# Experts 2 to 4 of an expert layer after attention: the first product of 768 tokens from seven block products in place of eight

### What is the reference?

```python
p = domain_probs / (domain_probs.sum(-1, keepdims=True) + 1e-09)
out = np.zeros((N, D), dtype=np.float32)          # N 2304, D 512
for e in range(E):                                # E 4, F 1024
    h = np.maximum(x @ w1[e], 0.0)
    out += p[:, e:e + 1] * (h @ w2[e])
```

### What does the change do?

The first expert is worked as before. For experts 2 to 4 two rounds become one wide step of 768 tokens. For the first product the 512 rows of w1, its 1024 columns and the 768 tokens are each cut in two; the four blocks of w1 and of x are combined into seven operands each (three raw, four sums), and seven block products take the place of eight. A hidden tile is then put together out of products that are added in PSUM and copies of products that are added by VectorE in `snap`. The second product of the expert keeps its matmuls. x is stored to DRAM during attention, and each wide step loads its 768 tokens in two lots into the one buffer `xs`; the sum over experts is stored to DRAM tile by tile, and loaded again into three tiles `acc`. The second product of a wide step has six tiles of tokens and two banks.

The diff, cut to the constants, the transfers, and what ScalarE, VectorE and TensorE do in a wide step:

```diff
+M1, M5, M2, M6, M3, M7, M4 = range(7)
+WIDE = 2 * GROUP
+WIDES = NTOK // WIDE
+WIDE_TILES = WIDE // P
+LATER = (NEXP - 1) * WIDES
+QUADS = FT // 2
+HALF_K = KT // 2
+WCOLS = QUADS * HALF_K * P
+XCOLS = HALF_K * GROUP
+
+W_RAW, W_SUMS = [(M1, 0), (M2, 1), (M4, 3)], [M5, M7, M6, M3]
+X_RAW, X_SUMS = [(M1, 0), (M2, 2), (M3, 3)], [M5, M7, M6, M4]
+BLOCK_NAMES = ("11", "12", "21", "22")
+F_ORDER = [f for q in range(QUADS) for f in (q, q + QUADS)]
...
+        quad_banks = [[bank[0], bank[1], bank[3]], [bank[4], bank[6], bank[7]]]
+        y_later = [bank[2], bank[5]]
...
+        def later(s):
+            return 1 + s // WIDES, s % WIDES
+
+        def quads_beside(r):
+
+            return range(QUADS // 2 * (r - BESIDE), QUADS // 2 * (r - BESIDE + 1)) if r < BESIDE + 2 else ()
+
+        def new_quads(s):
+
+            e, g = later(s)
+            return range(QUADS) if g == WIDES - 1 and e + 1 < NEXP else ()
...
+            def load_x(s, k):
+
+                if s == 0 and k == 0:
+                    sp.wait_ge(x_kept, 16 * BATCH)
+                    sp.wait_ge(h_ready[FT - 1], ROUNDS)
+                n = s * HALF_K + k
+                if n > 0:
+                    sp.wait_ge(xc_lo_done, 7 * (n - 1) + len(X_RAW))
+                g = later(s)[1]
+                src = x_dram.rearrange("p (h k c) -> p h k c", h=2, k=HALF_K)[:, :, k, g * WIDE:(g + 1) * WIDE]
+                sp.dma_start(xs[:, :].rearrange("p (h c) -> p h c", h=2), src).then_inc(xs_in, 16)
+
+            def store_first(r, t):
+                at = (r * TILES + t) * P
+                sp.wait_ge(acc_done[t], r + 1)
+                sp.dma_start(acc_dram[at:at + P, :], acc[t][:, :]).then_inc(acc_kept[t], 16)
+
+            def acc_uses(s, t):
+
+                return GROUPS + s * 2 + t // TILES
+
+            def load_acc(s, t):
+                at = later(s)[1] * WIDE + t * P
+                sp.wait_ge(acc_kept[t % TILES], 16 * acc_uses(s, t))
+                sp.dma_start(acc[t % TILES][:, :], acc_dram[at:at + P, :]).then_inc(acc_in[t % TILES], 16)
+
+            def store_acc(s, t):
+                e, g = later(s)
+                at = g * WIDE + t * P
+                sp.wait_ge(acc_later[t % 2], s * TILES + t // 2 + 1)
+                sp.dma_start((out if e == NEXP - 1 else acc_dram)[at:at + P, :], acc[t % TILES][:, :])\
+                  .then_inc(acc_kept[t % TILES], 16)
+
...
+            for s in range(LATER):
+                e, g = later(s)
+                if g == 0:
+                    for f in range(FT):
+                        for c in tile_chunks(e, "w2", f):
+                            load_chunk(c)
+                for t in range(TILES):
+                    load_acc(s, t)
+                if s + 1 < LATER:
+                    load_x(s + 1, 0)
+                for q in new_quads(s)[:1]:
+                    for c in quad_chunks(e + 1, q):
+                        load_chunk(c)
+                for t in range(WIDE_TILES):
+                    store_acc(s, t)
+                    if t + TILES < WIDE_TILES:
+                        load_acc(s, t + TILES)
+                    if t == 0 and s + 1 < LATER:
+                        load_x(s + 1, 1)
+                    for q in new_quads(s)[t:t + 1] if t > 0 else ():
+                        for c in quad_chunks(e + 1, q):
+                            load_chunk(c)
+            for t in range(TILES):
+                sp.wait_ge(acc_kept[t], 16 * acc_uses(LATER, t))
...
+            def quad_hi(e, q):
+
+                n = (e - 1) * QUADS + q
+                need(act, m_done[M4], ((e - 1) * WIDES - 1) * QUADS + q + 1)
+                for i, at in W_RAW:
+                    c = quad_chunks(e, q)[at]
+                    act.wait_ge(stage_in[at], (c // STAGES + 1) * 16)
+                    act.activation(wc_hi[:, wc_cols(i, q)], stage[at][:, :], ACT.Copy).then_inc(wc_hi_done, 1)
+                for m, i in enumerate(W_SUMS):
+                    act.wait_ge(w_sum_done, len(W_SUMS) * n + m + 1)
+                    act.activation(wc_hi[:, wc_cols(i, q)], w_sum(i), ACT.Copy).then_inc(wc_hi_done, 1)
+
+            def x_hi(s, k):
+                n = s * HALF_K + k
+                if s == 0:
+                    act.wait_ge(h_ready[FT - 1], ROUNDS)
+                else:
+                    act.wait_ge(m_done[M4], s * QUADS)
+                act.wait_ge(xs_in, 16 * (n + 1))
+                for i, at in X_RAW:
+                    act.activation(xc_hi[:, xc_cols(i, k)], x_block(at), ACT.Copy).then_inc(xc_hi_done, 1)
+                for m, i in enumerate(X_SUMS):
+                    act.wait_ge(x_sum_done, len(X_SUMS) * n + m + 1)
+                    act.activation(xc_hi[:, xc_cols(i, k)], x_sum(i), ACT.Copy).then_inc(xc_hi_done, 1)
+
+            def keep_m(n, name, src, ready, done):
+
+                act.wait_ge(ready, n + 1)
+                act.activation(snap[:, hidden_cols(name, n % QUADS)], src[:, 0:GROUP], ACT.Copy).then_inc(done, 1)
+
+            def block_hi(n, name):
+                cols = hidden_cols(name, n % QUADS)
+                if name == "21":
+                    act.wait_ge(m_done[M4], n + 1)
+                    src = quad_banks[n % 2][0][:, 0:GROUP]
+                else:
+                    act.wait_ge(c_done[name], n + 1)
+                    src = snap[:, cols]
+                act.activation(hs_hi[:, cols], src, ACT.Relu).then_inc(hs_hi_done[name], 1)
 
...
+            for k in range(HALF_K):
+                x_hi(0, k)
+            for s in range(LATER):
+                e, g = later(s)
+                for q in range(QUADS):
+                    n = s * QUADS + q
+                    a_bank, _, c_bank = quad_banks[n % 2]
+                    keep_m(n, "11", a_bank, m_done[M1], m1_kept)
+                    if q > 0:
+                        block_hi(n - 1, "22")
+                        block_hi(n - 1, "21")
+                    keep_m(n, "22", c_bank, m_done[M5], m5_kept)
+                    block_hi(n, "11")
+                    keep_m(n, "12", a_bank, m_done[M6], u2_kept)
+                    block_hi(n, "12")
+                    if g == 0:
+                        for f in (2 * q, 2 * q + 1):
+                            for c in tile_chunks(e, "w2", f):
+                                weights_hi(c)
+                block_hi(n, "22")
+                block_hi(n, "21")
+                if s + 1 < LATER:
+                    for k in range(HALF_K):
+                        x_hi(s + 1, k)
+                for q in new_quads(s):
+                    quad_hi(e + 1, q)
 
...
+            def quad_sums(e, q):
+                a11, a12, a21, a22 = [stage[at][:, :] for at in range(STAGES)]
+                n = ((e - 1) * QUADS + q) * len(W_SUMS)
+
+                need(dve, wc_sums_split, ((e - 1) * QUADS + q) * (len(W_SUMS) - 1))
+                for c in quad_chunks(e, q):
+                    dve.wait_ge(stage_in[c % STAGES], (c // STAGES + 1) * 16)
+                dve.tensor_tensor(w_sum(M5), a21, a22, ALU.add).then_inc(w_sum_done, 1)
+                dve.tensor_tensor(w_sum(M7), a11, a21, ALU.subtract).then_inc(w_sum_done, 1)
+                dve.wait_ge(w_sum_done, n + 1)
+                dve.tensor_tensor(w_sum(M6), w_sum(M5), a11, ALU.subtract).then_inc(w_sum_done, 1)
+                dve.wait_ge(w_sum_done, n + 3)
+                dve.tensor_tensor(w_sum(M3), a12, w_sum(M6), ALU.subtract).then_inc(w_sum_done, 1)
+
+            def quad_lo(e, q):
+                n = ((e - 1) * QUADS + q) * 7
+                srcs = [(i, stage[at][:, :], stage_free[at]) for i, at in W_RAW]
+
+                srcs += [(i, w_sum(i), stage_free[2] if i == W_SUMS[0] else wc_sums_split) for i in W_SUMS]
+                for m, (i, src, done) in enumerate(srcs):
+                    dve.wait_ge(wc_hi_done, n + m + 1)
+                    cols = wc_cols(i, q)
+                    dve.tensor_tensor(wc_lo[:, cols], src, wc_hi[:, cols].bitcast(F32), ALU.subtract).then_inc(done, 1)
+
+            def x_make_sums(s, k):
+                b11, b12, b21, b22 = [x_block(at) for at in range(4)]
+                n = s * HALF_K + k
+                dve.wait_ge(xs_in, 16 * (n + 1))
+                if s == 0:
+                    dve.wait_ge(h_ready[FT - 1], ROUNDS)
+                need(dve, xc_lo_done, n * 7)
+                n *= len(X_SUMS)
+                dve.tensor_tensor(x_sum(M5), b12, b11, ALU.subtract).then_inc(x_sum_done, 1)
+                dve.tensor_tensor(x_sum(M7), b22, b12, ALU.subtract).then_inc(x_sum_done, 1)
+                dve.wait_ge(x_sum_done, n + 1)
+                dve.tensor_tensor(x_sum(M6), b22, x_sum(M5), ALU.subtract).then_inc(x_sum_done, 1)
+                dve.wait_ge(x_sum_done, n + 3)
+                dve.tensor_tensor(x_sum(M4), b21, x_sum(M6), ALU.subtract).then_inc(x_sum_done, 1)
+
+            def x_lo(s, k):
+                n = (s * HALF_K + k) * 7
```

(284 more changed lines are left out.)

### What did one profiled run look like?

How to read it: one execution, slowest core, us unless ns; L and a number is a source line. 1 busy time by engine, 2 the same in 40 slices (tenths; PEclk the granted TensorE clock), 3 DMA queues, 4 the chain that set the end, 5 groups by cost and what they waited for, 6 DMA issues and landing times.

```text
span 985.4 us, 14403 instructions
## 1 busy us (share of the span) xinstructions
PE 946.7 (96%) x5536; PEld 852.7 (87%) x5536; DVE 416.7 (42%) x983; ACT 294.8 (30%) x762; POOL 170.4 (17%) x170
## 2 busy tenths in 40 slices
PE   4777999999999999999999999999999999999998
PEld 4667988979898899889989988998899889988987
DVE  4987878877622253322222433222233343222221
ACT  4677655554411142112011412211123222111200
POOL 5798855554200000000000000000000000000000
PEclk9999999999999999999999999999999999999999
DMA  7576644442100021100000211000001120000000
GB/s 205 153 193 175 168 125 122 125 123 68 32 29 0 1 86 54 33 1 1 1 1 1 78 41 54 1 1 1 1 1 61 38 73 11 33 33 14 19 33 33
DMA packets 39571, 54.67 MB, mean 55 GB/s; under 512 B 7600, under 2 KB 30928, under 8 KB 39376
## 3 DMA queue, kind: packets, MB, share of 16 engines
q1 hardware_dynamic: 39504, 53.75, 19.2%
HBM read 47.88 MB, written 5.85 MB: 55 GB/s over the span
## 4 chain that ended last, share of the span: by engine, by line
PE 91%; DMA 3%; DVE 2%; SPq 1%; issue 1%; ACT 1%; POOL 1%; DVEq 0%; POOLq 0%; ACTq 0%
PE bank L734 41%; PE bank L725 41%; PE bank L695 5%; PE bank L709 3%; PE bank L678 2%; DMA inv_dram<-probs 1%; DMA qk_raw<-qk 1%; SPq L259 1%; DVE pt_lo L600 1%; DMA bias_dram<-bias_all 1%; DVE probs L556 0%; DMA inv_bc<-inv_dram 0%; ACT probs L438 0%; PE bank L717 0%; SPq L280 0%
## 5 line engine op out<-in xcount | busy, mean ns | idle before, releaser
L443 ACT ACTIVATE h_hi<-bank 128x384 fp32r<-128x384 f32 x192 | 94.2, 491 | 576.6 <-PE bank L725 576.6
L725 PE MATMUL bank<-xg_hi,w_hi 128*128 128x384 f32 x768 | 257.0, 335 | 0.0
L725 PE MATMUL bank<-xg_lo,w_hi 128*128 128x384 f32 x768 | 256.8, 334 | 0.0
L725 PE MATMUL bank<-xg_hi,w_lo 128*128 128x384 f32 x768 | 256.7, 334 | 0.0
L734 PE MATMUL bank<-w_hi,h_hi 128*128 128x512 f32 x576 | 228.0, 396 | 0.0
L734 PE MATMUL bank<-w_hi,h_lo 128*128 128x512 f32 x576 | 227.6, 395 | 0.0
L734 PE MATMUL bank<-w_lo,h_hi 128*128 128x512 f32 x576 | 227.5, 395 | 0.0
L606 DVE SCALAR_TENSOR_TENSOR h_lo<-bank,h_hi 128x384 fp32r<-128x384 f32 x192 | 106.9, 557 | 248.2 <-ACT h_hi L443 248.2
L725 PEld LDWEIGHTS bank<-xg_hi,w_lo 128*128 128x128 f32 x768 | 144.2, 188 | 1.0
L725 PEld LDWEIGHTS bank<-xg_hi,w_hi 128*128 128x128 f32 x768 | 144.2, 188 | 1.0
L725 PEld LDWEIGHTS bank<-xg_lo,w_hi 128*128 128x128 f32 x768 | 144.1, 188 | 0.0
(11 more groups left out here) (54 smaller groups left out, 897.3 us busy)
## 6 DMA issues: line engine op xcount, KB each, us to landing
qk_raw<-qk SPq DMA_DIRECT2D x64, 288.0 KB, 4.3
stage<-w SPq DMA_DIRECT2D x128, 128.0 KB, 2.3
inv_bc<-inv_dram SPq DMA_DIRECT2D x32, 144.0 KB, 2.9
out<-acc SPq DMA_DIRECT2D x18, 256.0 KB, 2.0
v_raw<-va SPq DMA_DIRECT2D x32, 128.0 KB, 2.3
bias<-bias_dram SPq DMA_DIRECT2D x21, 128.0 KB, 2.7
bias_dram<-bias_all SPq DMA_DIRECT2D x1, 1024.0 KB, 5.1
v_raw<-vb SPq DMA_DIRECT2D x32, 16.0 KB, 2.4
```

Of the source, the lines that this page charges most:

```text
L443: act.activation(h_hi[:, f * GROUP:(f + 1) * GROUP], ps[:, 0:GROUP], ACT.Relu).then_inc(h_hi_done[f], 1)
L725: last = pe.matmul(ps[:, 0:GROUP], wt[:, w], xt[:, at], start=n == 0, stop=n == 3 * KT - 1)
```

### What were the times without the change?

| what | before |
|---|---|
| time, median of 3 runs | 988.83 us (986.77 to 989.22) |
| the profiled execution's own time | 987.19 us |
| its span in the trace | 985.4 us, 14403 instructions |
| PE (TensorE matmul) busy | 946.7 us, 96% of the span |
| DVE (VectorE) busy | 416.7 us, 42% |
| ACT (ScalarE) busy | 294.8 us, 30% |
| POOL (GpSimd) busy | 170.4 us, 17% |
| granted TensorE clock, mean | 0.995 |
| DMA | 54.67 MB, mean 55 GB/s |
| chain that ended last, by engine | PE 91%, DMA 3%, DVE 2% |

### What happened to the run time?

New time over old: 1.0339, so slower.

The changed kernel takes 1022.24 us, the median of four runs (1021.46 to 1025.43), against 989.03 us before (986.77 to 990.5): a ratio of 1.0339, 95% interval 1.0319 to 1.0359. It is 33 us slower, though TensorE has 216 matmuls fewer. The profiled execution took 1025.43 us, span 1023.6 us.

A forecast was written before the change was run, and what follows sets the result against it. The prediction took TensorE alone to bound the rounds, with VectorE and ScalarE mostly idle. From 988.8 us it took 37.5 and added 49, 6, 4 and 3, giving 1013 us, range 992 to 1032.

The forecast's parts named there:

- Seven block products for eight: First product of the wide steps: 168 matmuls replace 192, saving 4.2 us a step, 37.5 us over nine.
- TensorE stands about 6 us in eight of nine steps: Second product: TensorE waits for tile 1's bank, needed for tile 3, because tile 1 is added late; 49 us.
- The links: Within a step's outputs: tile 0 added 10.5 us, lot 1 landed 17, tile 1 added 24, bank wanted 17.8.
- The wait for the first x: Start of the first wide step: it waits for its x as the other steps do, some 6 us.
- New weights at two changes of expert: At two changes of expert: making new weight sums costs about 4 us.
- Waits on copies between products: Between block products: waits on copies, with under 0.5 us of slack a quad, perhaps 3 us.
- The strongest way to the other side: Outputs: quicker VectorE SBUF sums split lot 1 before the bank is wanted; most stalls vanish, near 960 us; faster 0.14.

### Why the kernel became slower, and what the prediction had of it

The main cause: in each of eight wide steps TensorE stands at its fourth output tile, 48.2 us in all, because VectorE, in program order, splits the second lot of the next step's x ahead of adding output tile 1, and that lot's load waits in SyncE's queue until tile 0 is added and its store has landed. On top of the stands come some 20 us that the matmuls behind them lose at TensorE's lower clock. The two outweigh the 37.5 us that the seven products save. With that one load moved ahead of the store, and nothing else, the kernel took 962.55 us in place of 1022.24, with 5.2 us of such stands; with the lot split later on VectorE in six of the eight steps, 971.9 us; with the later loads left out and all other work kept, 953.51 us. Neither VectorE's work nor the traffic is too much by itself: both are the same in the first two of these kernels as in the change.

The forecast was 1013 us, 992 to 1032, slower at 0.80; measured 1022.24 us. The forecast mechanism was right: the second lot comes late, output tile 1 is added late, its bank stays held, and TensorE stands in eight of nine steps. That the sum is only 9 us low is in part luck, since two terms that it did not have, the slow clock and quicker output matmuls, went against each other. Point by point:

- Seven block products for eight save 37.5 us. Right: 29.16 us a wide step against 33.32. Without the later loads the span fell by 35.5 us, which this saving and the smaller terms make up to within 2.2 us.
- TensorE stands about 6 us in eight of nine steps, 49 us. Right: 48.2 us, 5.3 to 7.6 us each. The links were near too, counted in us from the start of the outputs of one step: tile 0 added 10.5 forecast, 9.5 measured; lot 1 landed 17, measured 16.6; tile 1 added 24, measured 22.7; bank wanted 17.8, measured 17.4 (22.7 less 5.3). A lot took VectorE 5.4 us, where 6.2 were forecast.
- The wait for the first x, 6 us: 6.7. New weights at two changes of expert, 4 us: 4.3, four stands, all in the first products after the new weights. Waits on copies between products, 3 us: none in any other step, so this term was 3 us too much.
- What the sum left out is the clock. It took every matmul at the pace of before, but behind a stand TensorE runs at 1.2 GHz first (512 columns in 0.43 us): in six of the steps the three tiles after it took 17.95 to 19.53 us, 112.4 us together where 98.0 are due (16.34 each, from 31.32 us for 138 matmuls in a step without a stand), and behind the wait for the first x the first wide step's products took 30.35 us in place of 28.10. Spans, waits and the other terms leave about 22 us for it. 16.6 are these two; about 3 more lie behind the stands of the two steps that bring new weights, where matmuls started 0.43 us apart in place of 0.23 as well; about 2 stay open. When VectorE was held from tile 1 with no load of x behind it, stands of 6.9 us were followed by the same slow tiles, 18.30 to 19.50 us, so it goes with the standing and not with the load. Of TensorE's clock the Trainium skill (TensorE: Matmul & The Clock Gate, section "What's actually happening") says that the throttled state is the default and that activity releases it; the rows agree, with a granted clock of 0.69 in the ten us behind a stand of 5.27 us and 1.00 later.
- Against it stood a gain that the sum did not have either: the output matmuls became quicker, 227.0 ns (31.32 us for 138) in place of 233.3 (16.80 for 72); why is not shown. Over nine wide steps that is 8.3 us, over the first expert's last three rounds 1.3 us. It hid nearly half of the clock term.
- Some 4 us of the profiled execution is attention that ended later (283.8 us against 279.5). In the four kernels of the experiments, whose program is that of the change up to there, it ended at 278.0 to 283.4 us, so it varies by this much where the program is the same; the profiled execution is the slowest of its four, 3 us over their median.
- The strongest way to the other side was that lot 1 would be ready before the bank is wanted, some 960 us. The place named for it, quicker sums on VectorE, did not come about (a subtraction of 384 columns took 0.55 us, where 0.56 was forecast), but the condition itself, brought about by the earlier load, gave 962.55 us.

### What carries over to other kernels?

When work for the next stage is put between the parts of this one, write down for each queue what stands ahead of what: here a store's wait held a load, the load held VectorE, and VectorE held a bank, though VectorE was busy for 55% of the span and the transfers for a third. The price of such a stand is its length and the slow clock behind it: 15.9 us on top of 41.2 in the kernel that held VectorE on its own. Before arithmetic is traded for memory traffic, look for the one buffer and the one queue that both must pass; moving a single load decided between 33 us lost and 26 us won.

### What did the runs show of the hardware that was not expected?

- Stands of TensorE from 5.3 to 7.6 us were followed by matmuls at the lower clock for some us; stands of at most 0.8 us, ten of them, left 72 matmuls at 16.61 to 16.63 us, 0.3 us over the 16.35 of an undisturbed run of them.
- The output matmuls, of one shape, take 233.3 ns before and 227 ns in the change and in the experiments where nothing slows them, in the first expert's rounds too (72 in 16.36 us, before 16.80), where their program is the same. The SBUF layout differs; whether that is the cause was not tried.
